# A shorter TensorE body for a last slot of at most 128 real rows

### What does this kernel compute?

```python
# first mixture, for each expert e (moe2 the same with top 2 of noisy logits)
logits = x @ w_gate
expert_idx = np.argmax(logits, axis=1)
for e in range(E):
    mask = expert_idx == e
    h = np.maximum(x[mask] @ w1[e], 0.0)
    out[mask] = gate_w[mask, None] * (h @ w2[e])
# second mixture
noisy_logits = logits + np.log1p(np.exp(x @ w_noise)) * noise
for e in range(E):
    for k in range(2):
        mask = top2[:, k] == e
        h = np.maximum(x[mask] @ w1[e], 0.0)
        out[mask] += top2_w[mask, k, None] * (h @ w2[e])
```

### Which lines change?

The tables, which VectorE makes from the counts of rows, get one more flag for each part (`half_last`): 1 where the last slot of the part has at most 128 real rows. In the second mixture a part of a single slot never has it, in the first mixture the first part of expert 0 never has it. TensorE reads the flag and runs such a slot through a second copy of the body with one group of rows: 128 columns in each first-layer matmul, and half as many second-layer matmuls. The transposes and all work of the other engines stay at 256 rows.

```diff
@@ -172,6 +172,8 @@
         t_cum = sb("t_cum", [1, 3, 2 * E + 3])
         t_first = sb("t_first", [1, 1])
         part_row = sb("part_row", [1, E + 2], i32)
+        t_subs, t_odd = sb("t_subs", [1, E], i32), sb("t_odd", [1, E], i32)
+        half_last = [sb(f"half_last_{m + 1}", [1, E + 1], i32) for m in range(2)]
         pad_at = [sb(f"pad_at_{m + 1}", [1, E + 2], i32) for m in range(2)]
 
 
@@ -824,8 +826,16 @@
                 if m == 0:
                     V.tensor_copy(pad_at[m][:, E:E + 1], t_cnt[:, 0:1])
                 V.memset(pad_at[m][:, parts:parts + 1], E * CAP).then_inc(pads_known[m], 1)
+                V.tensor_scalar(t_subs[:], t_cnt[:], float(P - 1), None, ALU.add)
                 link(V.tensor_scalar(t_int[:], t_cnt[:], float(SLOT - 1), None, ALU.add))
+                V.tensor_scalar(t_odd[:], t_subs[:], P.bit_length() - 1, None, ALU.arith_shift_right)
                 link(V.tensor_scalar(t_shift[:], t_int[:], SLOT.bit_length() - 1, None, ALU.arith_shift_right))
+                if m == 0:
+                    V.memset(half_last[m][:, 0:1], 0.0)
+                    V.tensor_scalar(half_last[m][:, 1:E], t_odd[:, 1:E], 1, None, ALU.bitwise_and)
+                    V.tensor_scalar(half_last[m][:, E:E + 1], t_odd[:, 0:1], 1, None, ALU.bitwise_and)
+                else:
+                    V.tensor_scalar(t_odd[:], t_odd[:], 1, None, ALU.bitwise_and)
                 zero = E + 1
                 slots = t_cum[:, 0, zero + 1:zero + 1 + parts]
                 if m == 0:
@@ -838,6 +848,7 @@
                     V.tensor_scalar(part_row[:, E:E + 1], slots[:, 0:1], float(SLOT), None, ALU.mult)
                 else:
                     link(V.tensor_scalar(slots, t_shift[:], 1.0, None, ALU.max))
+                    V.scalar_tensor_tensor(half_last[m][:, 0:E], slots, -1.0, t_odd[:], ALU.add, ALU.min)
                 end = zero + 1 + parts
                 turn = 0
                 for i, step in enumerate((1, 2, 4, 8)[:(parts - 1).bit_length()]):
@@ -1185,16 +1196,17 @@
                         T.transpose(bank[0][:, a * P:(a + 1) * P], rows[:, a, META:META + DM], ident[:])
                     T.transpose(bank[0][:, SLOT:SLOT + P], low_pair[:], ident[:]).then_inc(xt2_done[m], 1)
 
-                def layer1(s, e, p):
+                def layer1(s, e, p, subs=SUBS):
+                    width = subs * P
                     if p == 0:
                         pe.wait_ge(xl_ready[m], s + 1)
                     pe.wait_ge(w1_ready, PAIRS * (PART0[m] + e) + p + 1)
                     for i in range(2):
-                        dst = bank[1 + p][:, i * SLOT:(i + 1) * SLOT]
+                        dst = bank[1 + p][:, i * SLOT:i * SLOT + width]
                         f = slice((2 * p + i) * P, (2 * p + i + 1) * P)
-                        main, stacked = x_h[:, 0:SLOT], x_h[:, SLOT:2 * SLOT]
+                        main, rest, stacked = x_h[:, 0:width], x_l[:, 0:width], x_h[:, SLOT:SLOT + width]
                         T.matmul(dst, w1mh[:, f], main, start=True, stop=False)
-                        T.matmul(dst, w1mh[:, f], x_l[:], start=False, stop=False)
+                        T.matmul(dst, w1mh[:, f], rest, start=False, stop=False)
                         T.matmul(dst, w1ml[:, f], main, start=False, stop=False)
                         T.matmul(dst, w1lh[:, f], stacked, start=False, stop=False)
                         last = T.matmul(dst, w1ll[:, f], stacked, start=False, stop=True)
@@ -1202,7 +1214,7 @@
 
                 width = WY if m == 0 else D
 
-                def layer2(s, e, p):
+                def layer2(s, e, p, subs=SUBS):
                     if p == 0:
                         pe.wait_ge(y_ready[m], s)
                     pe.wait_ge(w2_ready, PAIRS * (PART0[m] + e) + p + 1)
@@ -1210,14 +1222,14 @@
                         pe.wait_ge(gates_low, e + 1)
                     pe.wait_ge(hh_ready[m], PAIRS * s + p + 1)
                     for c in range(2 * p, 2 * p + 2):
-                        for a in range(SUBS):
+                        for a in range(subs):
                             tok = slice(a * P, (a + 1) * P)
                             both = w2hl[:, c, :] if m == 0 else w2hl[:, c, :].rearrange("p (k w) -> p k w", k=2)[:, :, 0:D]
                             dst = bank[5 + a][:, 0:2 * WY] if m == 0 else bank[5 + a][:, 0:2 * WY].rearrange("p (k w) -> p k w", k=2)[:, :, 0:D]
                             T.matmul(dst, h_h[:, c, tok], both, start=(c == 0), stop=False)
                     pe.wait_ge(hl_ready[m], PAIRS * s + p + 1)
                     for c in range(2 * p, 2 * p + 2):
-                        for a in range(SUBS):
+                        for a in range(subs):
                             tok = slice(a * P, (a + 1) * P)
                             last = T.matmul(bank[5 + a][:, 0:width], h_l[:, c, tok], w2hl[:, c, 0:width], start=False,
                                             stop=(c == F // P - 1))
@@ -1231,17 +1243,20 @@
                     T.matmul(dst, before[:], both[:].rearrange("p a e -> p (a e)"), start=True, stop=False)
                     T.matmul(dst, ones_b[:], count2[:].rearrange("p a e -> p (a e)"), start=False, stop=True).then_inc(r_rank_done, 1)
 
-                def body(s, e):
+                def body(s, e, subs=SUBS):
                     for p in range(PAIRS):
-                        layer1(s, e, p)
-                    second_half(s, e)
-
-                def second_half(s, e):
+                        layer1(s, e, p, subs)
+                    second_half(s, e, subs)
+
+                def second_half(s, e, subs=SUBS):
                     transpose_rows(s + 1)
                     for p in range(PAIRS):
-                        layer2(s, e, p)
+                        layer2(s, e, p, subs)
                         if m == 0 and p == 2:
                             second_ranks(s)
+
+                def half_of(e):
+                    return pe.value_load(half_last[m][0:1, bass.ds(e, 1)], min_val=0, max_val=1)
 
                 transpose_rows(0)
                 for p in range(PAIRS):
@@ -1251,12 +1266,24 @@
                 start, more = slots_of(pe, m, 0)
                 second_half(0, 0)
                 with pe.If(more > 0):
-                    with pe.Fori(1, more + 1) as j:
-                        body(j, 0)
+                    if m == 0:
+                        with pe.Fori(1, more + 1) as j:
+                            body(j, 0)
+                    else:
+                        half = half_of(0)
+                        with pe.If(more > half):
+                            with pe.Fori(1, more + 1 - half) as j:
+                                body(j, 0)
+                        with pe.If(half > 0):
+                            body(start + more, 0, 1)
                 with pe.Fori(1, PARTS[m]) as e:
                     start, more = slots_of(pe, m, e)
-                    with pe.Fori(0, more + 1) as j:
-                        body(start + j, e)
+                    half = half_of(e)
+                    with pe.If(more + 1 > half):
+                        with pe.Fori(0, more + 1 - half) as j:
+                            body(start + j, e)
+                    with pe.If(half > 0):
+                        body(start + more, e, 1)
                 if m == 0:
                     second_ranks(total)
 
```

### What does the profiler show before the change?

One profiled execution on the slowest core, in us unless ns is written; L12 is line 12 of the kernel. 1 busy time (PEld: TensorE's weight loads), 2 busy tenths in 40 slices (PEclk: granted clock), 3 DMA queues, 4 the chain that ended last, 5 costly groups with the idle time before them and its releaser, 6 DMA issues.

```text
span 1916.8 us, 51788 instructions
## 1 busy us (share of the span) xinstructions
PE 1871.3 (98%) x14089; PEld 1823.8 (95%) x14090; DVE 1250.3 (65%) x4149; ACT 933.1 (49%) x2557; POOL 969.1 (51%) x1471
## 2 busy tenths in 40 slices
PE   8979999999999999799999999999999999999998
PEld 6658999999999999799999999999999999999998
DVE  5777787877877777655655655655655656556555
ACT  5555565555555555444544444544444445445444
POOL 4888655554444444544444444444444444444544
PEclk9999999999999999899999999999999999999999
DMA  8635443323323233322322322322322322322221
GB/s 274 230 118 149 125 132 99 128 89 121 114 83 118 76 121 105 122 63 63 98 63 63 98 63 63 106 63 68 100 63 65 98 63 63 104 63 80 82 63 49
DMA packets 114051, 187.34 MB, mean 98 GB/s; under 512 B 21723, under 2 KB 88275, under 8 KB 111719
## 3 DMA queue, kind: packets, MB, share of 16 engines
q1 hardware_dynamic: 73943, 106.58, 18.6%
q0 software_dynamic: 39936, 79.95, 12.6%
q10 hardware_dynamic: 144, 0.49, 0.1%
HBM read 113.18 MB, written 77.88 MB: 100 GB/s over the span
## 4 chain that ended last, share of the span: by engine, by line
PE 85%; DVE 6%; issue 4%; POOL 3%; DMA 1%; DVEq 1%; ACT 0%; POOLq 0%; ACTq 0%; SPq 0%
PE bank L1217 24%; PE bank L1222 14%; PE bank L1196 8%; PE bank L1197 8%; PE bank L1199 8%; PE bank L1198 8%; PE bank L1200 8%; POOL rows_of_mixture L1316 2%; PE bank L1185 2%; PE bank L1059 2%; DVE h_l L902 1%; PE bank L1135 1%; PE bank L1186 1%; DVE w1ml L698 1%; DVE w1ll L699 1%
## 5 line engine op out<-in xcount | busy, mean ns | idle before, releaser
L1217 PE MATMUL bank<-w2hl,h_h 128*128 128x384 f32 (+1 forms) x2832 | 654.7, 352 | 3.1 <-DVE w2hl L704 2.2
L594 ACT ACTIVATE h_h<-bank 128x512 fp32r<-128x512 f32 x708 | 423.4, 598 | 288.7 <-PE bank L1200 283.3
L902 DVE SCALAR_TENSOR_TENSOR h_l<-bank,h_h 128x512 fp32r<-128x512 f32 x708 | 477.2, 688 | 114.2 <-ACT h_h L594 82.5
L1217 PEld LDWEIGHTS bank<-w2hl,h_h 128*128 128x128 f32 x2832 | 469.1, 190 | 5.5 <-issue 3.6
L1222 PEld LDWEIGHTS bank<-w2hl,h_l 128*128 128x128 f32 x2832 | 418.1, 190 | 1.8 <-DVE h_l L902 0.3
L1222 PE MATMUL bank<-w2hl,h_l 128*128 128x192 f32 (+1 forms) x2832 | 417.3, 269 | 0.0
L1196 PE MATMUL bank<-x_h,w1mh 128*128 128x256 f32 x1416 | 404.2, 285 | 8.8 <-DVE x_h L866 8.8
L1197 PE MATMUL bank<-x_l,w1mh 128*128 128x256 f32 x1416 | 401.9, 284 | 0.0
L1198 PE MATMUL bank<-x_h,w1ml 128*128 128x256 f32 x1416 | 400.2, 283 | 0.0
L1199 PE MATMUL bank<-x_h,w1lh 128*128 128x256 f32 x1416 | 400.1, 283 | 0.0
L1200 PE MATMUL bank<-x_h,w1ll 128*128 128x256 f32 x1416 | 397.2, 280 | 0.0
(11 more groups left out here) (207 smaller groups left out, 2024.7 us busy)
## 6 DMA issues: line engine op xcount, KB each, us to landing
rows<-rows_of_mixture SPq DMA_DIRECT2D x179, 208.0 KB, 2.6
raw<-in_w_of_both SPq DMA_DIRECT2D x18, 1024.0 KB, 5.6
raw<-in_w_of_both SPq DMA_DIRECT2D x18, 768.0 KB, 5.1
out<-zeros SPq DMA_DIRECT2D x61, 192.0 KB
x_in<-in_x SPq DMA_DIRECT2D x15, 768.0 KB, 5.2
raw<-in_moe_w_turned SPq DMA_DIRECT2D x8, 768.0 KB
rows_of_mixture<-pad_rows SPq DMA_DIRECT2D x22, 208.0 KB, 2.1
rows_of_mixture<-x_in,pos POOLq DMA_INDIRECT x248
```

The costliest lines, as they stand in the source:

```text
L594: nc.scalar.activation(h_h[:, 2 * p:2 * p + 2, :].rearrange("p c t -> p (c t)"), bank[1 + p][:], ACT.Relu).then_inc(hh_ready[m], 1)
L902: V.scalar_tensor_tensor(h_l[:, 2 * p:2 * p + 2, :].rearrange("p c t -> p (c t)"), bank[1 + p][:], 0.0, h_h[:, 2 * p:2 * p + 2, :].rearran ...
L1217: T.matmul(dst, h_h[:, c, tok], both, start=(c == 0), stop=False)
```

### What were the times without the change?

| | before |
|---|---|
| time, median of three runs | 1917.62 us |
| profiled execution: its time, its span | 1918.74 us, 1916.8 us |
| granted TensorE clock over the span, share of full speed | 0.991 |
| busy TensorE matmul, weight load | 1871.3 us (98%), 1823.8 us (95%) |
| busy VectorE, ScalarE, GpSimd | 1250.3 us (65%), 933.1 us (49%), 969.1 us (51%) |
| chain that ended last | PE 85%, DVE 6%, issue 4%, POOL 3% |
| L594 relu, runs | 708 (four for each slot) |
| L1196 to L1200, the first layer | 8% of the chain each |
| L1217, L1222, the second layer | 24% and 14% of the chain |

### What did the forecast say?

The prediction took TensorE to bound the kernel (98% busy) and summed 1917.6 - 2.0 (second-mixture starts) - 0.5 (end) + 0.7 (VectorE operations) = 1915.8 us, range 1911.5 to 1920.5.

### What happened to the run time?

Change in run time: +0.91%.

The changed kernel takes 1936.63 us (median of four runs, 1935.2 to 1939.35), beside 1918.76 us for the kernel before in the same comparison: 1.0091 times, 95% interval 1.0079 to 1.0104. By this ratio it is 17.5 us slower (the medians are 17.9 apart), though ten last slots now take the short body, six in the first mixture and four in the second.

The account below looks back on a forecast made before the run.

Parts of the forecast that it names:

- About nine short slots, five and four: Last slots of experts: 2304 padding rows over 16 experts give about nine short ones, five in first mixture, four in second.
- VectorE, not TensorE, sets when the slot after a last one starts: Next slot's first layer waits for VectorE: second mixture gains at most 0.6 us, estimated 0.5, four times (2 us); first 0.
- the work that TensorE saved: In a short last slot, TensorE would save up to about 4 us of its 9.65.
- Eleven waits of TensorE for VectorE cost 5.0 us, in the first mixture: First mixture: TensorE already waits for VectorE's low part of x, eleven waits, 5.0 us; faster TensorE only lengthens them, gain 0.
- The last slot's shorter body brings 0.5 us at the end: Very last slot, if short: its shorter second layer may bring up to 1 us at the end, counted half.
- A few small VectorE operations on the way to the tables cost 0.7 us: On the way to each table: a few tiny VectorE operations of 0.15 us, some 0.7 us slower in all.
- The one more load and two branches for each part fall mostly into time that TensorE would wait: TensorE's queue, each part: the extra load and branches mostly fall into waiting time; no term of their own in the sum.
- The strongest way to slower: Jump over or into the second body copy stalls TensorE's queue 0.5 us in 17 parts: about 1924 us; slower 0.12.

### Why was the prediction wrong?

The prediction was 1915.8 us, nearly no change, and the kernel took 1936.63. Point by point:

- *About nine short slots, five and four.* There were ten, six and four. Right.
- *VectorE, not TensorE, sets when the slot after a last one starts, so the saved work buys at most 0.6 us in the second mixture and nothing in the first.* Right in kind. Against a kernel that reads the flags but takes no short slot, the short body brought the next slot's start 0.7 us nearer in both mixtures (15.01 us from the transposes of the slot before instead of 15.76; 16.50 instead of 17.20), some 7 us in ten slots. Against the kernel before, nothing of it is left in either mixture: the next slot started 10.1 us and more after its forerunner in place of 9.65 (second mixture; once 9.9), and 11.2 in place of 10.6 (first). With the flag packed into the word that TensorE reads anyway, the gain forecast can be seen: 0.2 to 0.4 us at the three places of the second mixture (9.21, 9.49 and 9.40 us in place of 9.65) and about nothing in the first. The forecast counted four such places; the fourth short slot is the very last, with no slot behind it. And the work that TensorE saved was nearer 2.6 us a slot than 4: half of the second layer's 4.5 us, and only 0.32 us of the first layer, where a matmul with 128 columns starts 0.111 us after the one before and one with 256 columns 0.119 us.
- *Eleven waits of TensorE for VectorE cost 5.0 us, in the first mixture.* The reading was off: only five of the eleven stand at changes of part, 0.43 us each (2.2 us); five are 0.17 us one slot later, and one of 2.0 us is at the start of the second mixture (784 us). Nor was VectorE alone the last there: at the change at 434 us x was ready at 434.31, and the register work of TensorE's queue went on to 434.48, 0.06 us before the first matmul. The sum used none of this, since it put the gain there at 0.
- *The last slot's shorter body brings 0.5 us at the end.* It brought 1.1 us: from its transposes to the end of the span it is 13.6 us before and 12.6 after.
- *A few small VectorE operations on the way to the tables cost 0.7 us.* No such delay shows: from the last slot of the first mixture to the first of the second it is 20.86 us before and 20.84 after, and to the next one 12.25 and 12.05.
- *The one more load and two branches for each part fall mostly into time that TensorE would wait.* This step failed, and it is half of the loss by itself. TensorE's queue does this register work itself. Before, it took about 1.6 us (1211.02 to 1212.58) and ended while the last matmuls still ran: at the changes of part of the second mixture TensorE did not wait, so there was no spare time into which more of it could fall, as the forecast itself had noted ("no wait" there). The second read with its check and address adds 0.86 us (1223.78 to 1224.64), and TensorE now stands 0.88 us ahead of the next slot. With all flags 0, so with the reads and branches but no short slot, the kernel took 1929.72 us, 1.0046 times the kernel before: 8.8 us of the 17.5. With the short slots back and the flag packed into the word that is read anyway, it took 1925.43 us, 1.0023 times: 13 us better than the changed kernel, some 2.5 of them because the clock was at half for less time.
- *The strongest way to slower: a stall of TensorE's queue by 0.5 us at each of 17 parts, 1924 us.* The place was right and the stall longer, 1.0 us in the second mixture. It is register work of the loops and reads, not the jump into the second copy: with no short slot taken the stall is as long.
- *What was left out: the clock.* The prediction counted the time that TensorE would stand longer as a gain of 0, and its sum has no term for the clock. In a short slot TensorE did its work early and then stood 1.9 to 2.2 us, and at each of the nine places the granted clock then fell to half (1.2 GHz) for 3.4 or 6.8 us, in the middle of the next slot's first layer, which nothing hides. There it took 6.35 us instead of 4.85, so a fall of 3.4 us costs 1.5 us, and one of 6.8 us cost 2.5. Filling that idle time with 20 empty matmuls took away all nine falls and, net of what the filling itself costs (0.65 us a place), 9 us (ratio 1.0091 to 1.0044). With a full second layer and only the first layer narrow, none of the nine falls came either (1926.27 us, one run), though TensorE still stood 1.3 to 1.4 us before the next slot at six of them.

The main cause of the 17.5 us is thus twofold. The longer register work on TensorE's queue at the changes of part costs 8.8 us by itself (all flags 0), and it also lengthens the idle time behind a short slot (1.9 to 2.2 us with two reads, 1.3 to 1.7 with one). The falls of TensorE's clock behind nine short slots, 37.5 us at half clock, cost about 15.5 us (seven times 1.5 and twice 2.5, an estimate from the next slots' lengths), of which the filling gave back 9 net. Against both stand some 7.4 us that the ten short slots save (0.7 at each of nine, 1.1 at the end): 8.8 + 15.5 - 7.4 is about 17. With both repaired the kernel took 1.0013 times the kernel before. The two repairs alone gave 13 and 9 us and together 15, so they overlap (part of the 13 is half clock already), and part of what they free is taken by other waits, such as the one for y (0.6 us before, 3.5 us with both). At the changes of part without a wait for y 0.3 to 0.4 us of register work are left; how the last 2.2 us divide in full stays open.

The Trainium skill, "TensorE: Matmul & The Clock Gate", under "Terms", puts the penalty of a throttled stretch at its length times the share of the clock that is lost. By that the 37.5 us at half clock would cost an estimated 18.8 us. The traces come near it but stay below, with 1.5 us and not 1.7 for a stretch of 3.4 us, 15.5 in all: the first-layer matmuls were 0.119 us apart at full clock and 0.214 at half, less than twice as much.

The same page of the Trainium skill, under "Back-to-back issue gap", says that in a stream of weight loads and matmuls the spacing is set by both together. This case agrees in so far as the columns alone do not set it: halving them took the spacing from 0.119 only to 0.111 us.

### What carries over to other kernels?

Before a loop over data-dependent counts gets one more read or branch, look at what the engine's own queue does at that point: register work is free only as far as it runs ahead of work already queued, and here 0.86 us for a second read, and two branches, cost 1.0 us at each change of part in the second mixture. Pack a new flag into a word that is read anyway (13 of 17.5 us). Work that is taken from TensorE where another engine sets the next start turns into idle time, and a slot thinned in this way with 1.3 to 2.2 us of idle time behind it brought half clock for 3.4 or 6.8 us at every place; so first shorten the engine that is last (here VectorE, with its splits), or leave TensorE its work.

### What did the runs show of the hardware?

- Behind a short slot the granted clock fell at nine places of nine with idle times of 1.9 to 2.2 us before the next slot (changed kernel) and of 1.3 to 1.7 us (flag packed), and at none with 0.6 us or less (idle time filled). Behind a full second layer it fell at 3 of 17 changes of part with 1.3 to 1.9 us. At 1087.67 us the matmuls started again, and the half clock began at 1088.7.
- A releaser can be named though it was done long before: at 270.03 us in the first mixture the wait of L1208, the first matmul of a slot, was put down to VectorE's x_h, which had ended at 269.06. In the kernel before the same gap was 0.23 us. In the 0.97 us between, TensorE's queue did the rest of its register work, the last of it at 269.93.

```profile
268.47 0.59 DVE L877 TENSOR_TENSOR x_h<-bank,x_h 64x128 fp32r<-64x128 f32 x2
...
270.03 0.58 PE L1208 MATMUL bank<-x_h,w1mh 128*128 128x256 f32 x1 [2.13 <-DVE x_h L877]
```

- A read of a word from on-chip memory into a register of TensorE's queue took 0.30 us, the address work behind it 0.15 us.
